# Layer 1's last tile with its weight sums and splits at other steps, and six output groups of the last layer 2 step in six PSUM banks

## What was changed

In the last tile of layer 1 the first sums of x are parted in two: those that need only one finished store of `mid` (`kept_out` 16) stay before step 1, the others (`kept_out` 32) go before step 2. The weight sums of part j move from before step 2j + 2 to before step 2j + 3, and their low parts from step 2j + 3 to 2j + 4; the low part of j = 4 comes behind the tile. ScalarE's x splits come one hook later, and the weight split of j = 4 moves from layer 2's first step into the tile, with GpSimd's order to match. In the last step of layer 2 the six output groups write six banks, each waiting for what last read its bank; a group waits for the h parts of each 128-feature block just before it uses them; and VectorE's addition of group 5 of the step before comes behind the last h splits.

```diff
--- before.py
+++ after.py
@@ -335,6 +335,11 @@
         y_bank = [ps_out[:, 0, :], ps_out[:, 1, :]]
         p_bank = [ps_sc[:, :], ps_tr]
         o_bank = [ps_sc_odd, ps_out[:, 2, :]]
+        end_bank = [ps_sc_odd, ps_sc[:, :], ps_tr, ps_gate, ps_val, ps_out[:, 2, :]]
+        LAST_OUT = (DUOS * ROUNDS - 1) * GROUPS
+
+        def bank_of(G):
+            return end_bank[G - LAST_OUT] if G >= LAST_OUT else o_bank[G % 2]
 
         def w2_at(half, f, r):
 
@@ -690,13 +695,12 @@
                 tt(h_at(1, u, t), (t_z, t_s)[t][:, u, :], h_at(0, u, t).bitcast(F32),
                    ALU.subtract).then_inc(hl_done[t], 1)
 
-            for j in range(NF2 - 2):
+            for j in range(NF2 - 1):
                 w2_low_single(j)
-                for r in FIRST_USE[:EARLY][3 * j:3 * j + 3]:
+                for r in FIRST_USE[:EARLY][max(0, 3 * j - 3):3 * j]:
                     xc_rest(0, r)
             for r in FIRST_USE[EARLY:]:
                 xc_rest(0, r)
-            w2_low_single(NF2 - 2)
             w2_sums(pool, tt, NF2 - 1)
             for n in range(DUOS * ROUNDS):
                 p, d = n // ROUNDS, n % ROUNDS
@@ -918,11 +922,11 @@
             def after_step(f):
                 def go():
                     w2_high_single((f - 3) // 2)
-                    for r in FIRST_USE[:EARLY][3 * (f - 3) // 2:3 * (f - 1) // 2]:
+                    for r in FIRST_USE[:EARLY][max(0, 3 * (f - 5) // 2):3 * (f - 3) // 2]:
                         xc_high(0, r)
                 return go
 
-            layer1(TILES - 1, {f: after_step(f) for f in range(3, NF1 - 1, 2)}, w2_high_sums)
+            layer1(TILES - 1, {f: after_step(f) for f in range(3, NF1, 2)}, w2_high_sums)
 
             def copy_p5(n, u):
                 i = 2 * n + u
@@ -1000,7 +1004,6 @@
                 copy_p4(n, 1)
                 if n == 0:
                     mid_copy(TILES - 1, range(2, KT))
-                    w2_high_single(NF2 - 2)
                     w2_high_single(NF2 - 1)
                 if copies:
                     o_copy(n, 1)
@@ -1257,20 +1260,25 @@
             def first_sums():
 
                 dve.wait_ge(x_lo_done, TILES * KT)
-                dve.wait_ge(kept_out, 32)
+                dve.wait_ge(kept_out, 16)
                 tt(xc_sum(12), first_at(1, 0), first_at(0, 0), ALU.subtract).then_inc(xs_step, 1)
                 tt(xc_sum(2), first_at(0, 2), first_at(0, 1), ALU.subtract).then_inc(xs_step, 1)
-                tt(xc_sum(10), first_at(1, 0), first_at(1, 1), ALU.subtract)
-                dve.wait_ge(xs_step, 2)
+                tt(xc_sum(1), first_at(0, 0), first_at(1, 2), ALU.subtract)
+                dve.wait_ge(xs_step, 1)
                 tt(xc_sum(6), first_at(1, 1), xc_sum(12), ALU.subtract).then_inc(xs_step, 1)
-                tt(xc_sum(0), first_at(1, 2), xc_sum(2), ALU.subtract).then_inc(xs_step, 1)
-                dve.wait_ge(xs_step, 4)
-                tt(xc_sum(4), first_at(0, 1), xc_sum(6), ALU.subtract)
-                tt(xc_sum(5), first_at(1, 1), xc_sum(0), ALU.subtract).then_inc(xs_done, 1)
-                tt(xc_sum(1), first_at(0, 0), first_at(1, 2), ALU.subtract)
                 tt(xc_sum(11), first_at(0, 2), first_at(0, 0), ALU.subtract)
                 tt(xc_sum(8), first_at(1, 2), first_at(1, 0), ALU.subtract)
                 tt(xc_sum(7), first_at(1, 2), first_at(0, 2), ALU.subtract).then_inc(xl_done, 1)
+
+            def more_sums():
+
+                dve.wait_ge(kept_out, 32)
+                dve.wait_ge(xs_step, 3)
+                tt(xc_sum(0), first_at(1, 2), xc_sum(2), ALU.subtract).then_inc(xs_step, 1)
+                tt(xc_sum(4), first_at(0, 1), xc_sum(6), ALU.subtract)
+                tt(xc_sum(10), first_at(1, 0), first_at(1, 1), ALU.subtract)
+                dve.wait_ge(xs_step, 4)
+                tt(xc_sum(5), first_at(1, 1), xc_sum(0), ALU.subtract).then_inc(xs_done, 1)
 
             def low_sums(j):
                 dve.wait_ge(w2_sum_hi, j + 1)
@@ -1285,10 +1293,12 @@
                     if f == 1:
                         sum_violations()
                         first_sums()
-                    elif f % 2 == 0:
-                        w2_sums(dve, tt, (f - 2) // 2)
+                    elif f == 2:
+                        more_sums()
+                    elif f % 2 == 1:
+                        w2_sums(dve, tt, (f - 3) // 2)
                     else:
-                        low_sums((f - 3) // 2)
+                        low_sums((f - 4) // 2)
                 return go
 
             layer1(TILES - 1, {f: before_step(f) for f in range(1, NF1)})
@@ -1385,9 +1395,10 @@
                     dve.wait_ge(o_copied, copied_by(G))
                 else:
                     dve.wait_ge(o_added, added_by(G - GROUPS))
-                tt(acc[:, g, :], acc[:, g, :], o_bank[G % 2][:, 0:DM], ALU.add).then_inc(o_added, 1)
+                tt(acc[:, g, :], acc[:, g, :], bank_of(G)[:, 0:DM], ALU.add).then_inc(o_added, 1)
 
             LAST = DUOS * ROUNDS - 1
+            low_sums(NF2 - 2)
             for n in range(LAST + 1):
                 adds = n > 0 and n % ROUNDS != 1
                 if adds:
@@ -1429,11 +1440,10 @@
                 greater(n, 1, 0)
                 greater(n, 1, 1)
                 make_h2(n, 0)
-                if n == LAST:
-                    o_add(n, 5)
                 make_h2(n, 1)
             h_rest2(LAST, 1, 0)
             h_rest2(LAST, 1, 1)
+            o_add(LAST, 5)
             for g in range(GROUPS):
                 o_add(LAST + 1, g)
             dve.wait_ge(flag_ready, 1)
@@ -1680,17 +1690,24 @@
             def group(n, g):
 
                 G, t, s = GROUPS * n + g, g // 3, g % 3
-                if g % 3 == 0:
-                    pe.wait_ge(hh_done[t], 2 * n + 2)
-                    pe.wait_ge(hl_done[t], 2 * n + 2)
-                if G >= 2:
+                if G == LAST_OUT + 5:
+                    pe.wait_ge(o_added, added_by(LAST_OUT - 1))
+                elif G > LAST_OUT:
+                    if g in (1, 2):
+                        pe.wait_ge(h1_done, 2 * n + g)
+                    else:
+                        pe.wait_ge(ab2_done, 2 * n + g - 2)
+                elif G >= 2:
                     if (G - 2) // GROUPS % ROUNDS == 0:
                         pe.wait_ge(o_copied, copied_by(G - 2))
                     else:
                         pe.wait_ge(o_added, added_by(G - 2))
-                bank = o_bank[G % 2][:, 0:DM]
+                bank = bank_of(G)[:, 0:DM]
                 for u in range(2):
                     f = 2 * (n % ROUNDS) + u
+                    if g % 3 == 0:
+                        pe.wait_ge(hh_done[t], 2 * n + u + 1)
+                        pe.wait_ge(hl_done[t], 2 * n + u + 1)
                     for i, (h, w) in enumerate(((0, 0), (0, 1), (1, 0))):
                         ins = mm(bank, h_at(h, u, t)[:, s * P:(s + 1) * P], w2_out(w, f),
                                  start=(u == 0 and i == 0), stop=(u == 1 and i == 2))
```

## The computation

```python
# attention: batch 4, heads 8, seq 768, head_dim 48
for t in range(S):
    state = alpha[:, :, t, :, None] * state + np.einsum('bhd,bhe->bhde', k[:, :, t], v[:, :, t])
    y[:, :, t] = np.einsum('bhd,bhde->bhe', q[:, :, t], state)
x = y as 3072 tokens x 384
# layer 1: w_gate, w_val 384 x 1536, w_out 1536 x 384
gate = 1.0 / (1.0 + np.exp(-(x @ w_gate)))
x = gate * (x @ w_val) @ w_out
# layer 2: w1, w2, w3 384 x 768, w_out 768 x 384
h = np.maximum(np.maximum(x @ w1, x @ w2), x @ w3)
out = h @ w_out
```

## The kernel as it stood

| | before |
|---|---|
| median of 3 runs | 826.69 us |
| profiled execution, its time / its span | 826.96 us / 825.2 us |
| TensorE matmul busy (share of the span) | 805.4 us (98%) |
| VectorE busy | 528.3 us (64%) |
| ScalarE busy | 318.8 us (39%) |
| GpSimd busy | 213.2 us (26%) |
| granted TensorE clock, mean | 0.995 |
| idle before the value products of L1554, most of it for `h_sb` of L1165 | 10.6 us, 9.4 us of it |
| chain that ended last | PE 89%, DVE 6%, issue 2%, ACT 1%, DMA 1% |

### Its profile

One profiled execution on the slowest core, in us unless ns is written; L12 is line 12 of the kernel. 1 busy time (PEld: TensorE's weight loads), 2 busy tenths in 40 slices (PEclk: granted clock), 3 DMA queues, 4 the chain that ended last, 5 costly groups with the idle time before them and its releaser, 6 DMA issues.

```text
span 825.2 us, 17129 instructions
## 1 busy us (share of the span) xinstructions
PE 805.4 (98%) x6781; PEld 737.7 (89%) x6781; DVE 528.3 (64%) x1270; ACT 318.8 (39%) x619; POOL 213.2 (26%) x224
## 2 busy tenths in 40 slices
PE   8999999999999999999999989899999999999997
PEld 8899999999999988778787867689999999999997
DVE  8777556456657555644574368866677667667666
ACT  4655333333334343333333314345352352353331
POOL 1000111021111101200110004337783583584110
PEclk9999999999999999999999999999999999999999
DMA  7451111111111111311110211213001101200001
GB/s 295 142 212 50 56 49 50 56 49 50 56 49 50 55 53 50 106 55 52 49 49 2 87 57 43 72 39 115 2 1 56 60 1 39 77 1 29 30 1 60
DMA packets 15394, 49.66 MB, mean 60 GB/s; under 512 B 2224, under 2 KB 5808, under 8 KB 14544
## 3 DMA queue, kind: packets, MB, share of 16 engines
q1 hardware_dynamic: 15248, 48.49, 16.7%
q10 hardware_dynamic: 64, 0.05, 0.0%
HBM read 39.09 MB, written 8.26 MB: 57 GB/s over the span
## 4 chain that ended last, share of the span: by engine, by line
PE 89%; DVE 6%; issue 2%; ACT 1%; DMA 1%; ACTq 0%; DVEq 0%
PE ps_gv L1554 22%; PE ps_out L1578 18%; PE ps_gv L1560 11%; PE ps_pair L1695 4%; PE ps_out L1695 4%; PE ps_out L1667 3%; PE ps_out L1669 3%; PE ps_out L1668 3%; DVE w_sum L432 3%; PE ps_gv L1669 2%; PE ps_gv L1667 2%; PE ps_gv L1668 2%; PE ps_pair L1528 2%; PE ps_pair L1510 1%; PE ps_pair L1461 1%
## 5 line engine op out<-in xcount | busy, mean ns | idle before, releaser
L1554 PE MATMUL ps_gv<-x_hi,w_hi 128*128 128x384 f32 (+1 forms) x504 | 183.2, 364 | 10.6 <-DVE h_sb L1165 9.4
L1554 PE MATMUL ps_gv<-x_hi,w_lo 128*128 128x384 f32 (+1 forms) x504 | 181.1, 359 | 0.0
L1560 PE MATMUL ps_gv<-x_lo,w_hi 128*128 128x384 f32 (+1 forms) x504 | 154.3, 360 | 0.0
L1165 DVE TENSOR_TENSOR h_sb<-act_sb,ps_gv 128x384 f32<-128x384 f32 (+1 forms) x84 | 51.1, 609 | 104.9 <-PE ps_gv L1560 104.9
L726 ACT ACTIVATE h_hi<-h_sb 128x384 fp32r<-128x384 f32 (+1 forms) x84 | 48.0, 571 | 174.9 <-DVE h_sb L1165 174.5
L1554 PEld LDWEIGHTS ps_gv<-x_hi,w_hi 128*128 128x128 f32 x504 | 94.6, 188 | 21.1 <-DVE h_sb L1165 11.1
L1560 PEld LDWEIGHTS ps_gv<-x_lo,w_hi 128*128 128x128 f32 x504 | 93.9, 189 | 9.0
L1554 PEld LDWEIGHTS ps_gv<-x_hi,w_lo 128*128 128x128 f32 x504 | 94.8, 188 | 7.9
L618 POOL TENSOR_TENSOR inbuf<-inbuf,decay 112x512 f32<-112x512 f32 x18 | 23.2, 1287 | 287.5 <-DVE decay L1051 268.6
L775 ACT ACTIVATE act_sb<-ps_gv 128x384 f32<-128x384 f32 (+1 forms) x84 | 45.0, 535 | 125.9 <-PE ps_gv L1560 125.9
L1129 DVE TENSOR_TENSOR h_lo<-h_sb,h_hi 128x384 fp32r<-128x384 f32 (+1 forms) x84 | 51.7, 616 | 49.8 <-ACT h_hi L726 49.8
(11 more groups left out here) (274 smaller groups left out, 1734.3 us busy)
## 6 DMA issues: line engine op xcount, KB each, us to landing
inbuf<-att_in SPq DMA_DIRECT2D x23, 704.0 KB, 4.6
mid<-w SPq DMA_DIRECT2D x12, 576.0 KB, 7.5
inbuf<-att_in SPq DMA_DIRECT2D x23, 256.0 KB, 2.8
inbuf<-w SPq DMA_DIRECT2D x6, 768.0 KB, 4.3
out<-acc SPq DMA_DIRECT2D x24, 192.0 KB, 1.9
kept<-mid SPq DMA_DIRECT2D x3, 1152.0 KB, 4.2
raw<-kept SPq DMA_DIRECT2D x3, 1152.0 KB, 5.2
mid<-att_in SPq DMA_DIRECT2D x1, 704.0 KB, 8.7
```

The source lines that it names most:

```text
L1165: nc.vector.tensor_tensor(h_sb[:, 0:w], act_sb[:, 0:w], ps_val[:, 0:w], ALU.mult).then_inc(h_done, 1)
L1554: mm(bank, w_at(half, f, c + k * P, total=total), x_hi[:, k, 0:w], start=(k == 0 and half == 0), stop=False)
L1560: return mm(bank, w_at(0, f, c + k * P, total=total), x_lo[:, k, 0:w], start=False, stop=(k == KT - 1))
```

## On the chip

The edit saved 1.7% of the run time.

The changed kernel takes 812.75 us (median of four runs, 812.72 to 812.86) against 826.65 us before in the same comparison: a ratio of 0.9832 with a 95% interval of 0.9815 to 0.9849, 13.9 us less. The profiled execution took 812.76 us with a span of 810.9 us; its mean granted clock is 1.0 instead of 0.995.

What follows compares the result with a forecast made beforehand. TensorE was taken to bound the kernel nearly everywhere. 826.7 - 14.1 (tile) - 1.0 (end) + 1.5 (layer 2's start) = 813.1 us; it predicted 813.0 us, between 809.5 and 817.5.

Steps and rivals of the forecast that it cites:

- The tile: Layer 1's last tile: TensorE's losses of 3.94, 3.71, 4.50 and 1.91 us go, 14.1 us in all.
- the first stall: Layer 1's last tile: the 3.94 us stall goes once VectorE begins with the first store and moves four sums to step 2.
- The collision with GpSimd: Layer 1's last tile: first seven weight sums took 1.50 us in one part, 5.88 in the next, while GpSimd was splitting.
- A wrong half sentence: Layer 1's last tile: weight sums moved to the odd step would just about fit beside TensorE even at 8 us.
- Layer 2's start: Before layer 2's first copies: ScalarE's weight split and two x splits, VectorE's low part; 1.5 us of new waiting charged.
- The end: Last output groups: weight loads stand 1.08 us for an addition freeing a bank; six banks remove it, about 1.0 us.
- The strongest way to the other side: Weight sums stay slow, layer 2's first step waits, old stalls only change places: about 829 us; chance of slower 0.02.

## Looking back

### Why the prediction was right

The prediction was 813.0 us, and 812.75 us were measured. The main cause: in layer 1's last tile VectorE delivered `h_sb` late, and the change took away both reasons. One is that the sums of x (differences of its blocks for layer 2) waited for a store that seven of the eleven didn't need (with only these sums parted the kernel took 821.46 us, 5.3 us less by the ratio to the kernel before on the same chip). The other is that VectorE's weight sums ran while GpSimd was splitting: with the sums left in place and only the splits moved out of their way, the kernel went from 821.46 to 814.6 us, 6.9 us; and with the sums in their new place and the splits put back onto them, the changed kernel became 5.8 us slower. With only the end changed it took 2.0 us less than the kernel before (825.11 against 827.14).

- **The tile, 14.1 us foretold, 13.9 us measured.** The prediction didn't add up the listed stalls (9.4 us in the profile) but compared the time between marks in the trace with what TensorE's matmuls take at their full rate (2.04 us for nine). That also takes in the slow clock behind two stalls (a mean of 0.72 over six microseconds each), and time that a list of waits doesn't show. Two small slips of 0.16 us cancel in it, by luck: its last mark, 545.16, is from the chain view, where the timeline has 545.00; and the first stall, taken at its listed 3.94 us, cost 4.10, as the matmul due at 479.94 (0.23 us after the one before) started at 484.04.
- **The collision with GpSimd.** That the slow weight sums go with GpSimd's splits the prediction read from two rows, 1.50 against 5.88 us for the first seven sums of a part. The trace of the kernel before shows how, in a single weight sum and the three GpSimd groups around it (VectorE, then GpSimd: start, us):

```profile
497.96 2.22 DVE L432 TENSOR_TENSOR w_sum<-inbuf 128x128 f32<-128x128 f32 x1
...
497.83 2.19 POOL L679 TENSOR_TENSOR w_lo<-inbuf,w_hi 128x896 fp32r<-128x896 f32 x1 [62.83 <-ACT w_hi L726]
499.99 2.08 POOL L644 TENSOR_TENSOR xc_mid<-sums,xc_mid 128x384 fp32r<-128x384 f32 x2
502.03 1.05 POOL L644 TENSOR_TENSOR xc_mid<-mid,xc_mid 128x384 fp32r<-128x384 f32 x1
```

The one sum of 128x128 that starts at 497.96 takes 2.22 us instead of 0.28 and ends at 500.18, just behind GpSimd's operation, which ends at 500.02. That reads as a wait, not as a slower run. The Trainium skill, page "SBUF — State Buffer", section "Who interferes with whom", says that a VectorE instruction with two SBUF inputs contends with a GpSimd instruction that reads SBUF. Its section "SBUF: two separate sides" says that of these two the one that starts first holds the shared pair of ports for its whole length and the other fully blocks. The rows agree, in both directions: after the change GpSimd's weight split of 128x896, started at 490.46 inside VectorE's low sums (490.19 to 491.81), takes 3.34 us, where alone it takes 2.12.

ScalarE's splits and the DMA also fell beside the slow sums. Windows part them, two of the kernel before with slow sums and one of the kernel after with quick ones (us; busy us and count of PE, PEld, DVE, ACT, POOL; PEclk; DMA share; GB/s):

```profile
497.50:500.00 2.50, 2.50 (x12) 2.06 (x11) 2.50 (x4) 1.98 (x5) 2.17 (x2) 1.00 0.00 0
500.00:503.40 3.40, 3.40 (x16) 2.82 (x15) 3.40 (x6) 0.00 (x0) 3.08 (x4) 1.00 0.68 210
...
496.80:498.40 1.60, 1.60 (x9) 1.33 (x8) 1.60 (x9) 0.00 (x0) 0.00 (x0) 1.00 0.33 134
```

From 497.50 to 500.00 no DMA ran, from 500.00 to 503.40 ScalarE did nothing, and the sums were slow in both; GpSimd worked in both. With the DMA at 134 GB/s and GpSimd idle, seven sums took 1.50 us.
- **A wrong half sentence.** The prediction said that even if the seventeen weight sums of a part took 8 us, they would just about fit beside TensorE in their new place. They don't: with the sums in the new place and the splits put on them again, all seventeen took about 7.8 us (the first seven 5.8), value products waited 0.74, 1.36 and 1.36 us, and the kernel took 818.83 us. The total came out right because the sums stayed short enough (1.50 to 3.13 us for the first seven).
- **Layer 2's start, 1.5 us charged, 2.0 us measured.** The prediction charged a weight split (part 4) and two x splits that now stand on ScalarE ahead of the copies of layer 2's first products, and a low part on VectorE. The first of these copies starts 4.90 us after layer 2's first matmul instead of 2.46, and TensorE waits 0.67 us for it, 0.39 for the copies of `mid` and 0.27 for a late `h_lo`. The three splits make 1.67 us of the 2.44. The rest is a step that the prediction left out, and VectorE's low part is not in the chain that ended last (after; start, us, what):

```profile
538.40 0.49 DVE w_sum L437 x2
...
538.91 1.38 ACT w_hi L730
540.29 0.52 ACT h_hi L730
```

The weight sums of part 4 now end only just before layer 2's first matmul, and ScalarE's split of these sums goes ahead of the last split of h (`h_hi`), which so starts 0.79 us later than before, counted from layer 2's first matmul. The term was 0.5 us too small.
- **The end, 1.0 us foretold, 1.3 us measured on TensorE, 2.0 us in the time.** The groups ran back to back, 6.09 us instead of 7.43 from the first group to the last matmul. The 2.0 us have an interval of 1.2 to 2.7, so the time alone doesn't tell them from 1.3. In the profiles the way from the start of the last addition to the end of the span is shorter too (3.1 to 3.6 us, against 3.9 to 4.3 with the old end); that wasn't foretold and isn't explained. That it makes up for what layer 2's start took beyond its charge, and the total comes within 0.3 us, is luck.

The strongest way to the other side, that the old stalls only change places, did not come: no product of the tile waits for `h_sb`.

### What to carry to other kernels

When the busiest engine stalls behind a helper engine, compare the same instruction's duration in a quiet and in a crowded stretch: here the seven small sums at 1.50 and 5.88 us pointed to the cause, and moving either side out of the way cured it. Size such a gain by what the busy engine would do at its full rate from one mark to a later one, not by adding up its listed waits, since the slow clock behind a stall belongs to the loss. Then look where the moved work lands: splits that leave one tile's stalls may stand in front of the next layer's first copies.

### What the runs showed of the hardware

A stream of small VectorE operations does not wait once for GpSimd and then run on: in the kernel before the seven sums were spread over GpSimd's whole stretch of four operations (497.55 to 503.43 against 497.83 to 503.08), and about one of them passed at each of GpSimd's ends (sums starting at 500.10, 501.11 and 502.14 took about 1.10 us each; GpSimd's operations ended at 500.02, 501.05, 502.06 and 503.08). VectorE's operations with one input in PSUM were not touched: after the change `h_sb` at 506.70 and at 531.18 ran in the midst of GpSimd's work and took 0.69 us as elsewhere, while `h_lo` beside it, with both inputs in SBUF, took 0.98 and 1.24 us instead of 0.69. And of the four stalls only two, of 3.94 and 1.96 us, were followed by a lower clock (a mean granted clock of 0.72 over the next six microseconds, and 1.00 behind those of 1.63 and 1.92 us).
